# A software-pipelined loop run two steps longer, its written tail re-ordered, and five identity products ahead of it

**Profile.** One profiled execution on the slowest core, in us unless ns is written; L12 is line 12 of the kernel. 1 busy time (PEld: TensorE's weight loads), 2 busy tenths in 40 slices (PEclk: granted clock), 3 DMA queues, 4 the chain that ended last, 5 costly groups with the idle time before them and its releaser, 6 DMA issues.

```text
span 1023.8 us, 27617 instructions
## 1 busy us (share of the span) xinstructions
PE 963.8 (94%) x6388; PEld 499.5 (49%) x6388; DVE 770.3 (75%) x2205; ACT 659.2 (64%) x1606; POOL 345.1 (34%) x564
## 2 busy tenths in 40 slices
PE   7777777999999999999999999999999999999896
PEld 5554333555555555555555555555555555555343
DVE  4786866788788787887887878878878788788563
ACT  4654644667666766676667666666676666667553
POOL 6880022333242343332422433324324333331100
PEclk9788989999999999999999999999999999999999
DMA  8966932212212112122121121221211212211000
GB/s 321 314 231 204 223 73 40 55 41 55 51 36 61 46 45 55 43 52 55 36 61 46 42 57 44 53 53 36 61 46 39 58 45 49 56 37 30 16 22 22
DMA packets 109453, 74.40 MB, mean 73 GB/s; under 512 B 77184, under 2 KB 94120, under 8 KB 108061
## 3 DMA queue, kind: packets, MB, share of 16 engines
q1 hardware_dynamic: 109405, 73.81, 27.2%
HBM read 40.81 MB, written 12.80 MB: 52 GB/s over the span
## 4 chain that ended last, share of the span: by engine, by line
PE 85%; DVE 6%; issue 3%; ACT 3%; DMA 3%; POOL 0%; ACTq 0%; SPq 0%; DVEq 0%; POOLq 0%
PE y L1444 45%; PE up L1470 24%; PE up L1457 8%; PE y L1528 2%; PE TB L1486 1%; DMA x_turned<-GW 1%; PE SM L1498 1%; PE TB L1514 1%; DVE GW L849 1%; DVE W1B L855 1%; DMA GW<-GW 1%; ACT GW L639 1%; DVE GW L974 1%; DVE hlo L999 1%; ACT W1B L657 1%
## 5 line engine op out<-in xcount | busy, mean ns | idle before, releaser
L999 DVE SCALAR_TENSOR_TENSOR hlo<-up,hhi 128x500 f16<-128x500 f32 x736 | 494.6, 672 | 175.7 <-ACT hhi L710 171.8
L710 ACT ACTIVATE hhi<-up 128x500 f16<-128x500 f32 x736 | 430.9, 587 | 215.6 <-PE up L1470 128.8
L1470 PE MATMUL up<-ytb,W1B 128*128 (+1 forms) x1104 | 274.0, 378 | 11.5 <-issue 11.2
L1444 PE MATMUL y<-hhi,W2A 128*128 128x500 f16 x736 | 216.0, 375 | 3.9 <-DVE hlo L999 3.8
L1444 PE MATMUL y<-hhi,GW 128*128 128x500 f16 x736 | 215.4, 374 | 0.8 <-DVE hlo L999 0.4
L1470 PEld LDWEIGHTS up<-ytb,W1B 128*128 x1104 | 108.1, 98 | 146.6 <-issue 36.6
L1457 PE MATMUL up<-E4T,GW 128*128 (+1 forms) x368 | 138.4, 379 | 8.6 <-DMA GW<-GW 8.6
L1444 PE MATMUL y<-hlo,W2A 128*128 128x500 f16 x368 | 137.7, 374 | 0.0
L1444 PE MATMUL y<-hlo,GW 128*128 128x500 f16 x368 | 137.4, 373 | 0.0
L617 POOL TENSOR_TENSOR st<-ss,root 125x4 f32<-125x4 f32 x46 | 47.7, 1037 | 245.0 <-ACT TB L736 245.0
L1444 PEld LDWEIGHTS y<-hhi,W2A 128*128 x736 | 68.7, 97 | 72.0 <-issue 19.3
(11 more groups left out here) (186 smaller groups left out, 1116.7 us busy)
## 6 DMA issues: line engine op xcount, KB each, us to landing
out<-yout SPq DMA_DIRECT2D x46, 250.0 KB
xraw<-in_x SPq DMA_DIRECT2D x42, 250.0 KB
GW<-in_x SPq DMA_DIRECT2D x10, 1024.0 KB, 5.2
wraw<-in_moe_w SPq DMA_DIRECT2D x14, 512.0 KB, 7.3
W1B<-in_moe_w SPq DMA_DIRECT2D x8, 512.0 KB, 8.9
spare<-in_moe_w SPq DMA_DIRECT2D x4, 512.0 KB, 10.9
GW<-GW SPq DMA_DIRECT2D x8, 256.0 KB, 8.0
hhi<-in_moe_w SPq DMA_DIRECT2D x2, 512.0 KB, 6.8
```

The costliest lines, as they stand in the source:

```text
L710: nc.scalar.activation(hhi[:, (u % UP) * CT:(u % UP + 1) * CT], ups[u % UP][:, 0:CT], ACT.Relu).then_inc(s["hi_done"], 1)
L999: nc.vector.scalar_tensor_tensor(hlo[:, o:o + CT], ups[u % UP][:, 0:CT], 0.0, hhi[:, o:o + CT], ALU.max, ALU.subtract).then_inc(s["lo_done ...
L1444: ins = mm(y[:, 0:CT], W[:, bass.ds(woff + (fb * 2 * C + o), C)], h[:, k * CT:(k + 1) * CT], start=opens and fb == 0 and n == 0, stop=fb = ...
L1470: ins = mm(ups[k][:, 0:CT], W1B[:, bass.ds(woff + (wl * F + fb * P), P)], ytb[:, bass.ds(yoff + yl * CW, CT)], start=n == 0, stop=n == 2)
```

**Old kernel.**

- measured, median of 3: 1027.46 us (1027.23 to 1027.82)
- profiled execution, its own time / span: 1025.64 us / 1023.8 us
- busy: PE 963.8 us (94%), DVE 770.3 (75%), ACT 659.2 (64%), POOL 345.1 (34%)
- chain of waits, share of the span: PE 85%, DVE 6%, issue 3%, ACT 3%, DMA 3%
- mean granted TensorE clock of the span: 0.977 of full speed
- granted clock and PE busy, 250 to 270 us (loop): 1.00, 19.99 of 20 us
- granted clock and PE busy, 156 to 168 us (loop's entry): 0.86, 6.09 of 12 us
- granted clock and PE busy, 950 to 954, 954 to 958 us: 0.86, 1.87 of 4 us; 0.71, 4.00 of 4 us
- granted clock and PE busy, 970 to 974 us: 1.00, 2.03 of 4 us

**Computes.**

```python
def mab(q, kv):                       # C = 128, scale = 1/sqrt(128)
    s = scale * (q @ kv.transpose(0, 2, 1))
    a = softmax(s)
    return a @ kv
h = mab(I, x)                         # x: (2, 11456, 128), I: 32 inducing points
x = mab(x, h)                         # -> 22912 points of 128
# first mixture: 8 experts, each token goes to its largest cosine logit
h1 = relu(x[mask] @ w1[e]); out[mask] = gate[mask] * (h1 @ w2[e])     # F = 1024
# second mixture: same form, logits = x @ w_gate + modality_bias[modality_id]
```

**Modification.** The loop runs from 0 to 43 instead of 41. For its last steps the loop also prepares chunks that do not exist (scores of chunks 46 and 47, first router of chunk 46); their points are loads of chunk 45 again and their results are not used. `half`, the batch of a chunk, is a new expression with the same values for the chunks 0 to 45. Only steps 44 and 45 are written out behind the loop. In them the unmixed version stands first and the mixed one behind it in an Else, and step 45 is written inside both versions of step 44 (`then`), so that no jump over the mixed version lies on the unmixed way. On TensorE, after step -1 and its two semaphore waits, five matrix products of the f32 identity (128 rows, 512 columns) into the bank `y2` stand ahead of the loop; nobody reads them.

```diff
--- before.py
+++ after.py
@@ -220,6 +220,7 @@
         block = ctx.enter_context(nc.Block())
 
         CJ, CF, CG = 11, 2, 5
+        SPARE = 2
 
 
         D_IND, D_EXPERTS, D_ENT, D_MT, D_MNEG, D_HW, D_H, D_HT = 3, 8, 9, 16, 17, 22, 25, 27
@@ -270,8 +271,8 @@
 
         def half(i):
 
-            return i // NCB if isinstance(i, int) else (i * 713) >> 14
-        assert all((i * 713) >> 14 == i // NCB for i in range(NCH))
+            return (i + 9) >> 5
+        assert all(half(i) == min(i // NCB, NB - 1) for i in range(NCH + SPARE))
 
         def hold(eng, name, val):
 
@@ -286,16 +287,20 @@
         def parts(c):
 
 
-            return [not isinstance(c, int) or 0 <= c + k < NCH for k in (0, 2, 1, 3, 4)]
+            ends = (NCH, NCH, NCH, NCH + SPARE - 1, NCH + SPARE)
+            return [not isinstance(c, int) or 0 <= c + k < end for k, end in zip((0, 2, 1, 3, 4), ends)]
 
         def all_steps(eng, step):
 
             for c in range(-2, 0):
                 step(c)
-            with eng.Fori(0, NCH - 4) as c:
+            with eng.Fori(0, NCH + SPARE - 4) as c:
                 step(c)
-            for c in range(NCH - 4, NCH):
-                step(c)
+
+            def rest(c):
+                step(c, (lambda: rest(c + 1)) if c + 1 < NCH else None)
+
+            rest(NCH + SPARE - 4)
 
         def run(tasks, slots):
 
@@ -393,7 +398,7 @@
             def load_raw(g):
                 if g > STREAMS:
                     sp.wait_ge(s["x_split"], 3 * (g - STREAMS))
-                sp.dma_start(xraw[0:TQ, :, :].rearrange("p j c -> p (j c)"), points_of(xf, g, 0, TQ)).then_inc(
+                sp.dma_start(xraw[0:TQ, :, :].rearrange("p j c -> p (j c)"), points_of(xf, min(g, NCH - 1), 0, TQ)).then_inc(
                     s["x_raw_loaded"], 16)
 
             def turn_points(g):
@@ -423,7 +428,7 @@
                 l2, l1, ry, rx, xq = parts(c)
                 if xq and c >= 0:
                     turn_points(c + 4)
-                    if c + 5 < NCH:
+                    if c + 5 < NCH + SPARE:
                         load_raw(c + 5)
                 if rx:
                     turn(c + 3)
@@ -570,7 +575,7 @@
             for m in (ytb,):
                 nc.gpsimd.memset(m[:, :], 0.0).then_inc(s["pads_cleared"], 1)
 
-            def gp_step(c):
+            def gp_step(c, then=None):
                 l2, l1, ry, rx, xq = parts(c)
                 p, t = c + 3, c + 1
                 if xq and not (isinstance(c, int) and c < 0):
@@ -616,6 +621,8 @@
                     gp.wait_ge(s["squares_ready"], p + 1)
                     nc.gpsimd.tensor_tensor(st[:, 2, :], ss[:, :], root[0:TQ, :], ALU.pow).then_inc(
                         s["norm_ready"], 1)
+                if then:
+                    then()
 
             gp_step(-4)
             gp_step(-3)
@@ -721,7 +728,7 @@
                         units(act.snap(npas, min_val=0, max_val=1 << 20) * NF, us, {})
                         act.reg_add(npas, npas, 1)
 
-            def act_step(c, alone=False):
+            def act_step(c, then=None, alone=False):
                 l2, l1, ry, rx, xq = parts(c)
                 p, q, t = c + 3, c + 4, c + 1
 
@@ -802,15 +809,25 @@
 
                 if l1 or l2:
                     m = act.snap(rm1, min_val=0, max_val=255) + act.snap(rm2, min_val=0, max_val=255)
-                    with act.If(m > 0):
-                        step(True)
-                    with act.Else():
-                        step(False)
+                    if isinstance(c, int) and l2:
+                        with act.If(m < 1):
+                            step(False)
+                            if then:
+                                then()
+                        with act.Else():
+                            step(True)
+                            if then:
+                                then()
+                    else:
+                        with act.If(m > 0):
+                            step(True)
+                        with act.Else():
+                            step(False)
                 else:
                     step(False)
 
             act.sem_inc(s["result_ready"], 1)
-            one, two = act_step(-4, True), act_step(-3, True)
+            one, two = act_step(-4, alone=True), act_step(-3, alone=True)
             high_down(0)
             high_down(1)
             run(one, [11])
@@ -1030,7 +1047,7 @@
                         units(v.snap(npas, min_val=0, max_val=1 << 20) * NF, us, {})
                         v.reg_add(npas, npas, 1)
 
-            def dve_step(c, alone=False):
+            def dve_step(c, then=None, alone=False):
                 l2, l1, ry, rx, xq = parts(c)
                 p, q, t, J = c + 3, c + 4, c + 1, c + 3
                 joint = rx or ry
@@ -1247,14 +1264,24 @@
 
                 if l1 or l2:
                     m = v.snap(rm1, min_val=0, max_val=255) + v.snap(rm2, min_val=0, max_val=255)
-                    with v.If(m > 0):
-                        step(True)
-                    with v.Else():
-                        step(False)
+                    if isinstance(c, int) and l2:
+                        with v.If(m < 1):
+                            step(False)
+                            if then:
+                                then()
+                        with v.Else():
+                            step(True)
+                            if then:
+                                then()
+                    else:
+                        with v.If(m > 0):
+                            step(True)
+                        with v.Else():
+                            step(False)
                 else:
                     step(False)
 
-            one, two = dve_step(-4, True), dve_step(-3, True)
+            one, two = dve_step(-4, alone=True), dve_step(-3, alone=True)
             run(one, (8, 9))
             low_down(0)
             low_down(1)
@@ -1431,7 +1458,7 @@
                     with pe.If(((m >> e) & 1) > 0):
                         one(layer(e * (2 * F), False), {}, ())
 
-            def pe_step(c, alone=False):
+            def pe_step(c, then=None, alone=False):
                 l2, l1, ry, rx, xq = parts(c)
                 f, p, q, t = c + 2, c + 3, c + 4, c + 1
                 joint = rx or ry
@@ -1585,14 +1612,24 @@
                             load_flags(c)
 
                 if l1 or l2:
-                    with pe.If(pe.snap(rmix, min_val=0, max_val=510) > 0):
-                        step(True)
-                    with pe.Else():
-                        step(False)
+                    if isinstance(c, int) and l2:
+                        with pe.If(pe.snap(rmix, min_val=0, max_val=510) < 1):
+                            step(False)
+                            if then:
+                                then()
+                        with pe.Else():
+                            step(True)
+                            if then:
+                                then()
+                    else:
+                        with pe.If(pe.snap(rmix, min_val=0, max_val=510) > 0):
+                            step(True)
+                        with pe.Else():
+                            step(False)
                 else:
                     step(False)
 
-            one, two = pe_step(-4, True), pe_step(-3, True)
+            one, two = pe_step(-4, alone=True), pe_step(-3, alone=True)
             h4_products(0)
             pe.wait_ge(s["ht16_ready"], 2)
             run(one, [5])
@@ -1608,11 +1645,14 @@
             pe.wait_ge(s["w2a_steps"], 3 * NE)
             pe.wait_ge(s["w_lo_ready"], NE)
 
-            def step(c):
-                pe_step(c)
+            def step(c, then=None):
+                pe_step(c, then)
                 if isinstance(c, int) and c == -1:
                     pe.wait_ge(s["g_repeated"], 16)
                     pe.wait_ge(s["w2b_lo_ready"], NE)
+                    for _ in range(5):
+                        mm(y2[:, :].rearrange("p (j n) -> p j n", n=P), ident[:, :],
+                           ident[:, :].unsqueeze(1).to_broadcast([P, 4, P]), start=True, stop=True)
 
             all_steps(pe, step)
```

**Outcome.** New time over old: 0.9919, so faster.

The changed kernel takes 1018.93 us, median of 6 runs (1015.9 to 1020.14), against 1027.64 us for the kernel before in the same series. The ratio is 0.9919, 95% interval 0.9899 to 0.994: 0.8% faster, 8.7 us by the medians. The forecast was 1022.7 us with a range from 1019.8 us.

What follows compares the result with a forecast made beforehand. TensorE was taken to bound the kernel inside the loop, with gaps at its edges read as instruction supply. Sum: 1027.46 - 4.4 (tail) - 0.4 (entry) = 1022.7 us, with 8 chances in 10 for 1019.8 to 1026.4.

Steps and rivals of the forecast that it cites:

- the "issue" idle at the loop's edges: At the loop's edges TensorE waits for nothing the profile names; these gaps were read as instruction supply.
- the credit for the tail: Behind the loop: moving two written steps into it gains 6.37 us, less a new exit gap; 4.4 us gained.
- The first term: Tail: two written steps of 43.65 us become looped steps of 37.28 us together, so 6.37 us go.
- the idle at the exit: New gap behind the loop, before the step without first layer: estimated 2 us, no lasting clock loss, at most 4.97.
- The pause ahead of the last step: The later written step's pause stays, as it mostly waits for flags.
- The loop's entry: Five identities, about 4.3 us, nearly fill 4.55 us of idle; 1.85 us of clock less possible delay, 0.4 us gained.

**Why the gain was larger than forecast, and came from another part.**

**The main cause.** The kernel became 8.7 us faster, ratio 0.9919 (0.9899 to 0.994), mainly because the unmixed steps behind the loop no longer jump over the mixed versions. With the old order alone put back, loop length and identity products kept, it took 1027.65 us, ratio 1.0025 (1.0005 to 1.0044) to the kernel before: nothing of the gain was left. With one jump put back, ahead of step 45, it took 1023.74 us, ratio 0.9982 (0.9966 to 0.9997). By the ratios this jump is worth about 0.6% or 6.5 us (0.9982 - 0.9919), and the second one 0.4% or 4.4 us (1.0025 - 0.9982); in the traces the tail, from the end of step 41 on, takes 67.7 us without a jump, 73.3 with one and 79.0 with two. The order was changed on TensorE, ScalarE and VectorE together, and no run separates them; TensorE's own idle there waits for no other engine in the profile. Such a jump cost twice in these two kernels: 2.9 to 4.2 us in which TensorE has nothing to execute, and then 1.9 to 2.6 us because its next twelve products run slower. The granted clock there is 0.57, 0.50 and 0.50 of full speed, so at or near the lower level of 1.2 GHz.

Neither cost is fixed. The kernel before entered step 44 by such a jump too, without idle. And its idle of 2.75 us ahead of step 43 took nothing from the clock: the twelve products behind it took 2.70 us, at a granted clock of 1.00. With the new batch expression alone, 3.22 us of idle were followed by 2.70 us for the twelve products, and the 2.62 us of idle a step later by 3.90.

**What the wait is.** The forecast read the "issue" idle at the loop's edges as missing instructions. The traces agree. In the kernel before, the idle at the loop's end was from 949.02 to 952.13 us, and the DMA view of 948 to 953 us has these packets of the queues that load instructions:

```profile
q8 instruction: 2, 0.03, 3.2%
q14 instruction: 1, 0.01, 0.4%
```

Within the loop the same view, 200 to 925 us, has in either kernel only

```profile
q14 instruction: 2, 0.02, 0.0%
```

and TensorE is busy for 724.71 of these 725 us before the change, though every looped step also jumps over its mixed version. These jumps cost nothing that the trace shows, and almost no instruction is loaded while they are taken. The views do not say which engine a packet serves, and packets alone prove no stall: in the changed kernel one packet of queue 8 lies between 984 and 987 us, where TensorE never idles.

The Trainium skill, "Runtime: NRT & Kernel Launch", section "Instruction fetch mechanics", says that instruction prefetch goes straight ahead in blocks of 16 KiB, and that a taken branch out of the loaded pages waits for a DMA fetch. By this rule a jump over a long mixed version stalls where its target is not loaded, and fall-through does not. The traces agree: 3.97 us of idle ahead of step 45 with one jump left, 0.41 us with none, and packets of 16 KB on queue 8 (18 packets, 0.29 MB). The packets of queue 14 are smaller, about 8 KB (21 packets, 0.16 MB).

**The step that failed: the credit for the tail.** The forecast gave 6.37 us to moving two written steps into the loop and took 2 us back for a new idle at its exit. The first term has about the right size (the two steps take 37.42 us as looped steps, 6.2 less than before) but the wrong cause, and the second had nothing behind it. Moving the steps does not by itself remove idle; with the old order kept, the idle went to steps 44 and 45 and the tail grew from 74.8 to 79.0 us. Removing the jumps with the loop at its old length gave a tail of 66.3 us, 8.5 less than before, and 1018.0 us. Taking the two steps into the loop then costs 1.4 us of tail: the looped steps of 18.73 and 18.69 us also do the stages that the written ones of 18.04 and 17.72 us leave out. So the tail's gain is 8.5 - 1.4 = 7.1 us, and the forecast had 4.4.

**The term that was mis-sized: the idle at the exit.** It was put at 2 us and is 0: the last product of the loop ends at 986.69 us, where the first of step 44 starts. The forecast had seen that the unmixed version now lies straight ahead, yet charged a remainder. Its bound, 4.97 us, was measured at a jump (3.11 us of idle and 1.86 us of clock), and there is no jump any more.

**The pause ahead of the last step** was said to stay at 0.79 us as it waits for flags. It is 0.41 us. It is 0.39 to 0.43 us in all three kernels whose written steps have no jump and 0.75 to 0.80 in the three with the old order and the old loop, so about half of it came with the jump. A pause of 0.34 us behind the first twelve products of step 44 is gone as well. Together with 0.17 us less for the first group of down products behind it, step 44 is 0.89 us shorter, and the forecast had nothing for it.

**The loop's entry** was counted as 0.4 us of gain, from 1.85 us of clock less some delay of the code's arrival. The delay did not occur here: the products take 4.29 us and TensorE goes on without idle, as it would if the loop's code arrives meanwhile. (With the same products, 0.47 and 0.52 us of idle followed them in the kernels with two jumps and with one.) The entry shrank from 8.93 to 6.82 us, by 2.1, and by 1.8 between the changed kernel without and with the products (8.63 and 6.82). Some 0.6 us of that are lost again in the rest of step 0, which takes 16.49 us with the products, 15.92 without them and 15.85 in the kernel before. In the times no gain of the products can be told: without them the changed kernel took 1018.48 us (ratio 0.9914, 0.989 to 0.9938). Added alone to the kernel before they made it slower, 1029.48 us (ratio 1.0037, 1.0016 to 1.0058). Its trace has a tail longer by 2.3 us, with a third idle of 1.91 us, and a loop longer by 1.8; but it is of the fastest of six executions, 1024.75 us, and does not account for the slower median.

**What the forecast did not have: the loop itself.** The forecast put it at nothing. The loop took 4.0 us more, against the gain: 0.64 us in the rest of step 0 and 3.35 us over steps 1 to 41, whose step went from 18.65 to 18.73 us. The differences in a step are about 0.04 us at the boundary of two steps and 0.04 us behind the second router. The new expression of the batch alone leaves 18.65, and leaving the identity products out leaves 18.74. With the longer loop and written steps that are not nested the step is 18.65 us with the new order inside them and 18.69 with the old one, although the loop's own text is the same. Nested steps behind the loop of the old length give 18.69. The position of code is left as a suspect, but it was not isolated; this cause stays open.

**The sum.** In the two traces: tail -7.1, entry -2.1, loop +4.0, and -1.7 ahead of the entry, in code that is the same: -6.9 us of span. The part from the entry on is 5.2 us, and the forecast had 4.8. That these are close is luck: the tail gave 2.7 us more than forecast and the entry 1.7 more, and the loop took 4.0 back. The time's 8.7 us is 1.8 more than the span's; the profiled execution of the kernel before, 1025.64 us, was 2 us below its median of 1027.64, and in two other series the kernel before had medians of 1025.78 and 1026.02 us. Against those the changed kernel's median is 6.9 and 7.1 us lower, and the ratio's interval, 6.2 to 10.4 us, holds all three.

**What to carry to other kernels.**

Where an engine idles with "issue" at the edge of a loop or a branch, look at the queues of instruction loads in that very idle. If packets stand there, it is worth a trial to lay the path that runs at run time straight ahead and put the rare version behind it, the code that follows included; the trial decides, as packets also stand where nothing idles. Price a stall on TensorE with the slower clock that may come after it: here between nothing and 2.6 us for the next twelve products. Before crediting a compound change, ask which part removes the cause: here, with the longer loop, the idle stood at other steps, and only the order removed it.

**What the hardware showed that was not expected.**

- Ten product instructions ahead of a loop changed the tail 790 us later: 77.1 instead of 74.8 us, with a new idle of 1.91 us. A shift of the code against its loads would explain it, but no run isolates that. The effect of one small edit on another stage has to be read from the trace.
- The same loop text ran with steps of 18.65, 18.69 and 18.73 us in kernels that differ only behind the loop (one jump left, two jumps, none), each constant to about 0.02 us from step 2 on. The 0.08 us between the first and the last are 3.4 us over 42 steps, more than the 1.8 us that the identity products save at the entry.
- The length of an idle does not tell what the clock takes after it. The first twelve products behind 4.55 and 4.53 us of idle took 4.38 and 5.17 us (the kernel before and the one with the new batch expression); behind 3.22 us they took 2.70, with no loss, and behind 2.62 us they took 3.90.
